# A two-block filter network on TensorE split into pairs of 64-row tiles, and stage 1 started with two filter chunks

### Which function is being tuned?

```python
def _attn_ref(x, v, pos_emb, w1, w2):          # x, v: (1, 12480, 128); pos_emb: (12480, 64)
    h_mlp = np.maximum(pos_emb @ w1, 0.0) @ w2  # w1: (64, 64), w2: (64, 128)
    h_filt = h_mlp * np.exp(-0.01 * np.arange(S))[:, None]
    u = x * v
    y = irfft(rfft(u, 2 * S) * rfft(h_filt, 2 * S))[:S]
    return x * y

def reference(...):
    x = _attn_ref(...)
    x = relu(x @ w_in) ** 2 @ w_out                     # d_ff = 2048
    h = x @ w_in2
    return (relu(h) + alpha * minimum(h, 0)) @ w_out2
```

### What does the change do?

Each product of the filter network becomes two, one for each half of the rows (64 rows, 98 weight columns, 64 moving columns), placed on the upper and the lower half of TensorE's rows; the off-diagonal zeros are no longer multiplied. The two halves write to the two banks of the pair, and VectorE's view of the banks follows. The order of stage 1's chunks begins with two "r" chunks in place of "u", "r"; the number of chunks of each kind is the same.

```diff
-    order = "u" + "ruuru" * 8 + "u" * 7
+    order = "rruuu" + "ruuru" * 7 + "u" * 8
...
-                last = nc.tensor.matmul(two_banks(i % 4)[:R, n * P:(n + 1) * P], pos_sb[:, at], w1_sb,
-                                        start=True, stop=True)
+                for half in range(2):
+                    own = slice(N1 * half, N1 * (half + 1))
+                    last = nc.tensor.matmul(two_banks(i % 4)[:R, 8 * N1 * half + N1 * n:8 * N1 * half + N1 * (n + 1)],
+                                            pos_sb[own, at], w1_sb[own, own], start=True, stop=True,
+                                            tile_position=(N1 * half, 0))
             last.then_inc(mlp_done, 1)
...
-            src = two_banks(i % 4)[:R, :].rearrange("p (n h o) -> p h o n", n=8, h=2)
+            src = two_banks(i % 4)[:R, :].rearrange("p (h n o) -> p h o n", n=8, h=2)
```

### Where does the old version spend its time?

How to read it: one execution, slowest core, us unless ns; L and a number is a source line. 1 busy time by engine, 2 the same in 40 slices (tenths; PEclk the granted TensorE clock), 3 DMA queues, 4 the chain that set the end, 5 groups by cost and what they waited for, 6 DMA issues and landing times.

```text
span 1359.6 us, 20841 instructions
## 1 busy us (share of the span) xinstructions
PE 1351.2 (99%) x7391; PEld 1135.4 (84%) x7391; DVE 1125.2 (83%) x1409; ACT 1128.3 (83%) x1513; POOL 180.1 (13%) x200
## 2 busy tenths in 40 slices
PE   9999999999999999999999999999999999999999
PEld 8988888888888888888888888888888888888887
DVE  6889899568798879888888878887888878887888
ACT  3678888368888888888888888888888888888887
POOL 4547888310000000000000000000000000000000
PEclk9999999999999999999999999999999999999999
DMA  8548996620000000000000000000000000000000
GB/s 270 175 127 255 283 292 219 197 73 29 24 10 31 33 24 9 8 9 1 8 8 9 8 0 8 8 8 1 8 8 8 8 0 9 8 8 0 8 9 15
DMA packets 53551, 75.42 MB, mean 55 GB/s; under 512 B 5317, under 2 KB 37547, under 8 KB 53467
## 3 DMA queue, kind: packets, MB, share of 16 engines
q1 hardware_dynamic: 52299, 73.45, 17.0%
q10 hardware_dynamic: 1104, 0.73, 0.2%
q0 software_dynamic: 64, 0.07, 0.0%
HBM read 54.93 MB, written 19.23 MB: 55 GB/s over the span
## 4 chain that ended last, share of the span: by engine, by line
PE 95%; DVE 2%; ACT 1%; DMA 1%; issue 1%; POOL 0%; SPq 0%; ACTq 0%; DVEq 0%
PE ps L215 13%; PE ps L230 13%; PE ps L216 13%; PE ps L217 13%; PE ps L231 13%; PE ps L232 13%; PE ps L843 5%; PE ps L882 4%; PE ps L858 3%; PE ps L935 3%; PE ps L866 2%; PE ps L851 1%; PE ps L826 1%; DVE stage L431 0%; DVE g_lo L445 0%
## 5 line engine op out<-in xcount | busy, mean ns | idle before, releaser
L445 DVE TENSOR_TENSOR g_lo<-stage,g_hi 128x1024 fp32r<-128x1024 f32 (+2 forms) x196 | 234.8, 1198 | 150.1 <-ACT g_hi L340 149.5
L230 PE MATMUL ps<-g_hi,w_hi 128*128 128x512 f32 (+2 forms) x800 | 308.9, 386 | 1.1 <-DVE x_lo L421 0.7
L215 PE MATMUL ps<-x_hi,w_hi 128*128 128x512 f32 (+2 forms) x800 | 309.9, 387 | 0.0
L216 PE MATMUL ps<-x_hi,w_lo 128*128 128x512 f32 (+2 forms) x800 | 307.3, 384 | 0.0
L217 PE MATMUL ps<-x_lo,w_hi 128*128 128x512 f32 (+2 forms) x800 | 307.2, 384 | 0.0
L231 PE MATMUL ps<-g_hi,w_lo 128*128 128x512 f32 (+2 forms) x800 | 307.1, 384 | 0.0
L232 PE MATMUL ps<-g_lo,w_hi 128*128 128x512 f32 (+2 forms) x800 | 307.1, 384 | 0.0
L350 ACT ACTIVATE relu<-ps 128x1024 f32<-128x1024 f32 (+2 forms) x200 | 201.6, 1008 | 95.4 <-PE ps L217 93.0
L431 DVE SCALAR_TENSOR_TENSOR stage<-stage,alpha_sb 128x512 f32<-128x512 f32 (+2 forms) x400 | 276.5, 733 | 0.3
L383 ACT ACTIVATE stage<-ps,sign_sb 128x512 f32<-128x512 f32 (+2 forms) x400 | 250.8, 673 | 1.3 <-PE ps L217 0.3
L480 DVE TENSOR_TENSOR g_lo<-g,g_hi 128x1024 fp32r<-128x1024 f32 (+2 forms) x200 | 239.3, 1197 | 12.4 <-ACT g_hi L371 12.2
(11 more groups left out here) (71 smaller groups left out, 1277.6 us busy)
## 6 DMA issues: line engine op xcount, KB each, us to landing
g_dram<-work SPq DMA_DIRECT2D x48, 256.0 KB, 3.8
work<-dft_back SPq DMA_DIRECT2D x66, 128.0 KB, 3.8
gt<-g_dram SPq DMA_DIRECT2D x10, 784.0 KB
gt<-x_seq SPq DMA_DIRECT2D x32, 196.0 KB
work<-v_seq SPq DMA_DIRECT2D x32, 196.0 KB
work<-dft_forward SPq DMA_DIRECT2D x49, 128.0 KB, 3.7
x<-x_gate SPq DMA_DIRECT2D x16, 390.0 KB, 4.8
out_t<-x SPq DMA_DIRECT2D x23, 256.0 KB, 2.0
```

What stands on the lines that cost most here:

```text
L215: nc.tensor.matmul(into[:, c, :t], w_hi[k][:, at], x_hi[layer][:, :t], start=True, stop=False)
L216: nc.tensor.matmul(into[:, c, :t], w_lo[k][:, at], x_hi[layer][:, :t], start=False, stop=False)
L230: nc.tensor.matmul(acc[layer][:, :t], w_hi[k][:, at], hi[:, c], start=first, stop=False)
L445: nc.vector.tensor_tensor(lo[:, :, :t], g2[at][:, :, :t], hi[:, :, :t].bitcast(FP32), ALU.subtract).then_inc(g2_lo_ready, 1)
```

### How long did it take before?

| what | us |
|---|---|
| time, median of 3 executions (lowest to highest) | 1363.16 (1362.83 to 1363.91) |
| the profiled execution's own time | 1361.73 |
| its span in the profile | 1359.6 |
| TensorE (PE) busy in the span | 1351.2 (99%) |
| VectorE (DVE) busy | 1125.2 (83%) |
| ScalarE (ACT) busy | 1128.3 (83%) |
| granted TensorE clock over the first 120 us | 1.00 |
| filter network's products (L826) in the chain that ended last, share of the span | 1% |

### What did the forecast say?

TensorE, busy 99% of the span, was taken as the bound. Faster fills less an exposed last window of 1.30 us, at a pace near 45 ns between two cases, gave 0.8 us saved: 1362.4 us, range 1360.6 to 1364.4.

### Did it help?

New time over old: 1.0057, so slower.

The changed kernel took 1369.44 us (median of 22 executions) against 1362.86 us for the kernel before (22 executions, same series): a ratio of 1.0057, with a 95% interval of 1.004 to 1.0074. (The ratios and their intervals are the record's estimates over all executions; the two medians alone give 1.0048.) It is slower, by about half a per cent.

What follows compares the result with a forecast made beforehand.

Steps and rivals of the forecast that it cites:

- the price of the fills: Filter network at the start: 32 half-width records a fill at about 45 ns each, against 16 at 113 ns before.
- What the start loses reaches the end: Whole kernel: TensorE is busy 99% of the span, so time gained or lost at the start should reach the end.
- A tiled record costs between 31 and 70 ns, near 45: Filter network: pace of one row-tiled product, bracketed by two earlier tiled paces, 31 and 70 ns; 45 ns taken.
- two cases: Fills: weight columns set the pace, near 50 ns, no change; or moving columns, about 35 ns, 2.2 us saved.
- The 31 ns row: Earlier profile row used as a pace for the fills: tiles with 64 weight columns, 2.00/64 = 31 ns a record.
- the 70 ns row: Earlier profile row: tiles of 64 rows, 128 weight and 128 moving columns, 1.12/16 = 70 ns a record.
- The last window is exposed, 1.3 us: Before stage 1: VectorE's last window, 1.30 us, formerly hidden under the u chunk, is waited for by an r chunk.
- The work behind is the same: After the start of stage 1: the remaining work was taken as unchanged, with no cost added.
- The strongest way to slower: Fills: no overlap, 57 ns a record, 1.81 us a fill, window costs 1.4 us: 1364.6 us; slower by over 0.2%: 0.09.
- The gain of up to 2.2 us: Start of stage 1: if moving columns set the pace, it begins at 16.8 instead of 18.90, 2.2 us saved.

### Why was the prediction wrong?

The forecast was 1362.4 us (1360.6 to 1364.4), with a chance of 0.80 for no change within 0.2%; measured were 1369.44 us and a ratio of 1.0057 (1.004 to 1.0074). The step that failed is the price of the fills: a pace near 45 ns a record, 1.4 us a fill, from the first fill on. In the profiled execution it was 84 ns and 2.67 us a fill, and stage 1 began 8.05 us later than before where the forecast had it 0.8 us earlier.

**Main cause.** The change replaces the network's 64 products of 128 rows and 128 moving columns by 128 products of 64 rows and 64 moving columns, row tiles (the tiles, below). Started right behind the short warm-up, these left TensorE at 1.2 GHz in the profiled execution until 32 us, where the old ones were at 2.4 GHz within their first microsecond in the profiled execution of before. A record of the new ones takes 44 ns at the upper level and 84 at the lower, so the network's products took 21.6 us, where they take 11.3 at full clock and the old ones took 15.2, and the first two stage 1 chunks 5.3 us instead of 2.7. With a warm-up of 14 products instead of 7, and the old chunk order, the tiled products took 1361.07 us against 1361.98 (ratio 0.9992, 0.9982 to 1.0001), and the executions lie within 3 us of each other (ten, on another chip) where those of the change lie within 17. With one of the two alone a loss remained: 1368.76 us with the tiles, the old order and the short warm-up, 1368.14 us with the tiles, the new order and the long warm-up, each against 1363.66.

The profiled execution is one of the ten long ones (1373.7 us or more). The median one looks to be of another kind. Of the twelve shorter executions, the seven of 1365.6 to 1370.2 us have a mean granted clock of 0.995 to 0.997, and the five others (1362.5 to 1365.3 us) of 0.999 or 1.000. This points to a clock that in the seven rose and later fell for a while, as it did in the profiled execution with the long warm-up and the new order (0.994). None of the twelve was traced, so what the median loss of 6.6 us is made of is argued from these means.

The Trainium skill's page "TensorE: Matmul & The Clock Gate", section "What's actually happening", says that "the default state is throttled, and activity releases the throttle". The traces agree with the default: records of 371 ns here and 247 ns behind a longer warm-up, for the same instruction. In the profiled execution 21.6 us of the tiled products without a gap did not release it. The forecast had no rival for that.

Where the 14.9 us between the two profiled executions went (stage 1 is a row of chunks, of kind u with x times v as data and of kind r with the filter network's result; the forward tables are what the first spectra behind it are multiplied with):

| piece | us | from |
|---|---|---|
| the fills, at low clock | 6.4 | last window begins at 25.51, was 19.11 |
| VectorE's last window no longer under a u chunk | 1.5 | PE idle 1.48 before stage 1 |
| first two chunks at low clock | 2.6 | 16 records from 26.95 to 32.30, against 20.77 to 23.50 with the new order and the old products |
| wait for the forward tables | 1.4 | PE idle 1.4 at 87 us |
| between 100 and 300 us | 2.8 | 14.9 less the 12.1 lost at 99.35 |

The four first make 11.9 of the 12.1. In the last piece lies a read-back of stored results, which TensorE waited for before as well (L938 is the last stage's product; in the stretch the granted clock is the 0.83 behind the 118 instructions):

```profile
PE ps L938 <- DMA stage<-g_dram: 1.8, 1, 1.8
...
260.00:270.00 10.00, 8.22 (x118) 0.83 0.88 241
```

The wait was 0.8 us before, and the granted clock 1.00 in every stretch there. The 1.0 us more of waiting and the 1.7 us that a clock of 0.83 costs in 10 us make 2.7 of the 2.8. Such a longer wait and a fall also show in the profiled executions of the tiles with the old order (1.4 us, 0.83) and with the long warm-up (2.2 us, 0.69); in the profiled execution with the long warm-up and the old order the difference from before did not grow after 87 us. What makes this read-back later in some executions was not tried.

**Point by point.**

- *What the start loses reaches the end, as TensorE is busy 99% of the span.* Right: 12.1 us lost at 99 us, 14.9 at the end.
- *A tiled record costs between 31 and 70 ns, near 45.* Right at 2.4 GHz: 44 ns in the execution with 14 warm-up products. The 45 was chosen between two cases and not derived, so there is luck in how close it came; with it, the forecast's own terms give 1.0 us saved and not 0.8 (6.44 + 7 x 1.44 + 1.3 = 17.8 for the end of the last window). What sets the pace is inferred from rows, as no run varied the weight columns alone: 98 weight and 64 moving columns over full height took 88 ns, against 113 with 128 moving, and two row tiles overlap to half of the 88. The Trainium skill's page "TensorE: Matmul & The Clock Gate", section "LDWEIGHTS (loading the stationary operand)", lets the load's time go with the columns and not with the rows; the load of 98 columns took 163 ns with 64 rows and 167 with 128, which agrees. The 31 ns row had only 49 moving columns; products with the same 64 weight columns and 98 moving ran at 1.50 us for 32, 47 ns. These five rows (31, 47, 44, 88 and 113 ns) fit a pace that follows the larger of the two numbers of columns; the 70 ns row does not fit, and no run tried it.
- *The fills run at such a pace from the first one on: 45 ns a record, 1.4 us a fill.* This is the step that failed: 84 ns and 2.67 us. The forecast took every price from records at full clock and had no term for the clock, whose column read 1.00 over the first 120 us. The network is where the clock first rises, and the products that raised it are the ones that were replaced: without any warm-up product the old ones still brought it up, losing 1.3 us.
- *The last window is exposed, 1.3 us.* Right: 1.47 us of idle TensorE with the new order alone.
- *The work behind is the same.* Missed, a second and smaller error. The new order starts the first unit spectrum one chunk earlier and frees the slot of the last u chunk's data one chunk later, and the forward tables are loaded behind that data. TensorE waited 1.4 us for them in the changed kernel and 1.5 with the new order alone. With the new order alone the kernel took 1366.18 us against 1363.66 (ratio 1.0011 to 1.003). In its profiled execution, the longest of ten, the two waits are 3 us and the clock fell behind the second; the five executions with a mean granted clock of 1.000 took 1364.1 to 1365.5 us and the five others 1366.9 to 1368.8, which suggests that the fall makes the longer ones.
- *The strongest way to slower is tiles that don't overlap, 57 ns a record.* Wrong kind: they overlap, and the true way to slower cost up to 16.6 us (1379.43 against 1362.86).
- *The gain of up to 2.2 us.* Mostly not to be had, it seems, even at full clock: the lowest executions of the change took 1362.5 us, where the lowest of before took 1361.1. That the exposed window and the tables' wait give back what the fills gain is argued, as no such execution was traced. With the long warm-up and the old order the first u chunk waited for GpSimd's product until 18.47 us.

**What stays open.** Which property of the tiled products leaves the clock low. With products of 64 moving columns over the full 128 rows, four executions took 1372.1, 1374.3, 1395.4 and 1397.5 us. In the one traced (1374.3) the clock rose in the first fill, which leans to half the rows, or their overlap, as the property; what made two of them 22 us longer was not traced, so this is not shown. Nor is it shown when the clock falls at a wait. It fell around waits of 1.48, 1.9 and 2.2 us (tiles, long warm-up, new order), 1.47 us (full height) and 1.49 us (new order alone). It held behind 1.47 us (new order alone, before stage 1), 1.4 us (the changed kernel, for the forward tables) and 1.77 us (tiles, long warm-up, old order). The length of the wait alone does not decide it.

### What carries over to other kernels?

Work at the start of a kernel can also be what raises TensorE's clock: before replacing dense products by fewer-row or fewer-column ones, ask whether the clock is already up there and whether the new ones would raise it, and price them at both levels. A kernel whose times spread into two groups where it had one is a reason to compare durations of one instruction form in two stretches. When an order of loads and consumers is shifted by one step, check both ends of it: here the cost of a start with r chunks came also at the far end, where the next stage's tables queue behind the last data.

### What did the runs show of the hardware that was not expected?

- The granted clock read 1.00 over stretches in which every record took the time of 1.2 GHz: 3.9 to 32 us of the changed kernel. It read 0.50 (new order alone, 80 to 85 us) and 0.57 (tiles with the long warm-up, 20 to 24 us) in the stretches behind a fall from the upper level. In these traces the column shows falls and not a clock that has never risen.
- Two products of 64 rows, 98 weight and 64 moving columns on the two halves of the rows took together what one such product takes over 128 rows: 2 x 44 against 88 ns.
- Once raised, the clock held through 11.3 us of tiled products, and fell behind a wait of 1.48 us; with the long warm-up and the old order it held through 11.45 us of them and a wait of 1.77 us.
- Without any warm-up product the kernel before lost only 1.9 us (1363.86 against 1361.98).
